# LSH-masked attention and two MLPs on one core: bit rows in place of bucket rows for the mask, a mean row for queries without a match, and a new order of work in a step

**Profiler page.** How to read it: one execution, slowest core, us unless ns; L and a number is a source line. 1 busy time by engine, 2 the same in 40 slices (tenths; PEclk the granted TensorE clock), 3 DMA queues, 4 the chain that set the end, 5 groups by cost and what they waited for, 6 DMA issues and landing times.

```text
span 853.7 us, 10839 instructions
## 1 busy us (share of the span) xinstructions
PE 788.9 (92%) x3777; PEld 654.1 (77%) x3777; DVE 376.1 (44%) x574; ACT 445.1 (52%) x811; POOL 352.8 (41%) x275
## 2 busy tenths in 40 slices
PE   1789888989889968999999999999999999999998
PEld 0578777878778856888888888888888888888886
DVE  3488777868778832222422242223222322232222
ACT  1567677767767723444544454445444444444443
POOL 3211543415434426444444444444444444444442
PEclk9899999999999988999999999999999999999999
DMA  4645548565585313333333233333333433343321
GB/s 122 173 122 148 125 126 206 130 166 123 131 220 150 110 38 102 99 99 99 90 95 90 96 99 99 99 92 93 91 94 99 148 99 97 91 138 95 98 88 50
DMA packets 50230, 96.72 MB, mean 113 GB/s; under 512 B 9216, under 2 KB 11264, under 8 KB 50176
## 3 DMA queue, kind: packets, MB, share of 16 engines
q1 hardware_dynamic: 50176, 96.03, 41.0%
HBM read 62.92 MB, written 3.19 MB: 77 GB/s over the span
## 4 chain that ended last, share of the span: by engine, by line
PE 74%; issue 6%; DVE 5%; DMA 4%; ACT 4%; SPq 4%; POOL 3%; ACTq 0%; POOLq 0%; DVEq 0%
PE ring L735 31%; PE ring L759 8%; PE trans L759 7%; PE ring L757 7%; PE trans L757 7%; PE out_acc L718 4%; DMA y_qk<-lo 3%; PE trans L702 3%; PE ring L690 2%; DVE pt_lo L539 2%; PE ring L691 2%; ACT pt_hi L418 1%; ACT probs L410 1%; PE out_acc L670 1%; DVE neg_max L527 1%
## 5 line engine op out<-in xcount | busy, mean ns | idle before, releaser
L332 POOL TENSOR_TENSOR wo_lo<-w_raw,wo_hi 128x512 fp32r<-128x512 f32 x96 | 124.2, 1294 | 292.8 <-ACT wo_hi L440 292.8
L735 PE MATMUL ring<-x_hi,wi_hi 128*128 128x512 f32 x384 | 152.8, 398 | 6.1 <-POOL x_lo L322 3.4
L735 PE MATMUL ring<-x_lo,wi_hi 128*128 128x512 f32 x384 | 152.8, 398 | 0.0
L735 PE MATMUL ring<-x_hi,wi_lo 128*128 128x512 f32 x384 | 152.5, 397 | 0.0
L447 ACT ACTIVATE act_raw<-ring 128x512 f32<-128x512 f32 x96 | 57.3, 597 | 156.4 <-PE ring L735 156.4
L327 POOL TENSOR_TENSOR wi_lo<-w_raw,wi_hi 128x512 fp32r<-128x512 f32 x96 | 124.5, 1297 | 10.8 <-ACT wi_hi L434 10.8
L410 ACT ACTIVATE probs<-ring,neg_max 128x768 f32<-128x768 f32 x96 | 86.2, 898 | 59.9 <-DVE neg_max L527 59.9
L527 DVE TENSOR_REDUCE neg_max<-ring 128x1 f32<-128x768 f32 x96 | 91.3, 951 | 56.7 <-PE ring L691 56.7
L621 DVE SCALAR_TENSOR_TENSOR act_raw<-act_raw,ring 128x512 f32<-128x512 f32 x48 | 33.0, 687 | 160.5 <-ACT act_raw L447 160.5
L618 DVE SCALAR_TENSOR_TENSOR act_raw<-act_raw,s_col 128x512 f32<-128x512 f32 x48 | 38.2, 796 | 147.6 <-ACT act_raw L447 147.6
L539 DVE TENSOR_TENSOR pt_lo<-trans,pt_hi 128x512 fp32r<-128x512 f32 x144 | 93.9, 680 | 6.2 <-ACT pt_hi L418 5.9
(11 more groups left out here) (91 smaller groups left out, 1362.1 us busy)
## 6 DMA issues: line engine op xcount, KB each, us to landing
w_raw<-in_w_in SPq DMA_DIRECT2D x96, 256.0 KB, 2.8
w_raw<-in_w_out SPq DMA_DIRECT2D x96, 256.0 KB, 2.5
raw<-in_qk SPq DMA_DIRECT2D x16, 384.0 KB, 4.0
x_qk<-hi SPq DMA_DIRECT2D x32, 192.0 KB, 4.5
y_qk<-hi SPq DMA_DIRECT2D x32, 192.0 KB, 5.0
y_qk<-lo SPq DMA_DIRECT2D x32, 192.0 KB, 5.1
x_qk<-buckets SPq DMA_DIRECT2D x32, 192.0 KB, 4.0
v_raw<-in_v SPq DMA_DIRECT2D x16, 192.0 KB, 4.2
```

The lines of the kernel that those rows point to most:

```text
L332: g.tensor_tensor(wo_lo[u % 2][:], w_raw[:, (2 * u + 1) % RW], words(wo_hi[u % 2][:]), ALU.subtract).then_inc(wo_lo_done, 1)
L735: m = mm(hid[u % 2], a[u % 2][:, w], c[:, x], start=n == 0, stop=n == 3 * KT - 1)
```

**Starting point.**

- time, median of 3: 853.47 us (851.26 to 859.34)
- profiled execution: 855.66 us, span 853.7 us
- PE busy: 788.9 us (92%)
- DVE / ACT / POOL busy: 376.1 / 445.1 / 352.8 us

**Task.**

```python
def _attn_ref(q, k, v, proj):          # q, k, v: (2, 8, 768, 64), proj: (64, 6), float32
    scale = 1.0 / np.sqrt(D)
    q_bits = (np.einsum('bhsd,dk->bhsk', q, proj) > 0).astype(np.int64)
    k_bits = (np.einsum('bhsd,dk->bhsk', k, proj) > 0).astype(np.int64)
    powers = 2 ** np.arange(n_bits)
    q_bucket = np.sum(q_bits * powers, axis=-1)
    k_bucket = np.sum(k_bits * powers, axis=-1)
    mask = q_bucket[:, :, :, None] == k_bucket[:, :, None, :]
    scores = scale * np.matmul(q, k.transpose(0, 1, 3, 2))
    scores = np.where(mask, scores, -1000000000.0)
    scores = scores - np.max(scores, axis=-1, keepdims=True)
    attn = np.exp(scores)
    attn = attn / (np.sum(attn, axis=-1, keepdims=True) + 1e-09)
    return np.matmul(attn, v)

x = attn_out.transpose(0, 2, 1, 3).reshape(1536, 512)
h = x @ w_in1                       # 512 -> 2048
x = (s * relu(h) ** 2 + b) @ w_out1 # 2048 -> 512
h = x @ w_in2
out = (h * clip(h + 3, 0, 6) / 6) @ w_out2
```

**Change tried.**

- The 64 bucket rows become 12 bit rows for queries and 12 for keys: the hash products with both signs of the projection, compared on VectorE against a threshold and weighted (queries -2^33 per set bit, keys 1). The signs on ScalarE, the pattern matmul and the building of the pattern go. The first score product contracts 76 rows in place of 128; the DMA places 12 rows in place of 64.
- A query with no key in its bucket is found by its row maximum; its weight becomes 1/768 times the sum of the values, which comes from two more columns per block (`BW` = 130 in place of 128: ones in `pt_hi`, zeros in `pt_lo`) of the value products, and is added by two more GpSimd operations per pair of heads. The flags and the sum `den + 1e-9` are GpSimd's.
- The loads and the placing of `hi` and `lo` come earlier in the DMA queue's order, the bits by themselves later.
- The first half of the output accumulator is read by ScalarE, in place of VectorE.
- In a step, ScalarE has the roundings of unit i-3 ahead of the exponential of unit i, and VectorE the remainders of unit i-3 ahead of the row maximum of unit i.
- The MLPs' first unit waits for the first four pairs of heads in place of seven, and the last pairs' work on GpSimd stands at other places between the weights' splits.

```diff
-UNLIKE = 2.0 ** 60
+MASKED = 1e9
+PENALTY = 2.0 ** 33
-ZR = 2 * BITS
+KROW = 32
+ZR = KROW + 2 * BITS
+XR = HD + 2 * BITS
+BW = P + 2
+OW = QT * BW
...
-        pt_hi = sb("pt_hi", [P, QT * QT, P], F32R)
-        pt_lo = sb("pt_lo", [P, QT * QT, P], F32R)
+        pt_hi = sb("pt_hi", [P, QT * QT, BW], F32R)
+        pt_lo = sb("pt_lo", [P, QT * QT, BW], F32R)
...
             for h in range(NH):
-                if h >= 2:
-                    bring_together(h - 2)
-                if h + 1 < NH:
-                    place(h + 1)
-                    place_buckets(h + 1)
-                if h >= 1:
-                    spread_inverses(h - 1)
                 if h + 3 < NH:
                     load_raw(h + 3)
                 if h + 1 < NH:
                     load_v(h + 1)
+                    place(h + 1)
+                if h >= 2:
+                    bring_together(h - 2)
+                if h + 1 < NH:
+                    place_bits(h + 1)
+                if h >= 1:
+                    spread_inverses(h - 1)
...
+            def flags(h):
+                at = slice(h * QT, (h + 1) * QT)
+                pool.wait_ge(max_done, (h + 1) * QT)
+                g.tensor_scalar(alike[:, at], neg_max[:, at], MASKED, 1.0, ALU.is_lt, ALU.mult
+                                ).then_inc(alike_done, 1)
+                g.tensor_scalar(inv[:, h, 1], neg_max[:, at], MASKED, 1.0 / SEQ, ALU.is_ge, ALU.mult
+                                ).then_inc(flags_done, 1)
+                pool.wait_ge(exp_done, (h + 1) * QT)
+                g.tensor_scalar(denom[:, at], den[:, at], 1e-9, 1.0, ALU.add, ALU.mult).then_inc(denom_done, 1)
...
+            def mean_of_values(pair):
+                to = rest[:].rearrange("r (t p) -> r t p", p=BW)[:, :, 0:P]
+                rows = inv_rows[:].rearrange("r w (p t) -> r w t p", t=QT)
+                g.tensor_scalar(to, rows[:, 1], even[pair % 2][:, P:P + 1], 1.0, ALU.mult, ALU.mult
+                                ).then_inc(mean_done, 1)
+
+            def add_mean(pair):
+                pool.wait_ge(norm_done, pair + 1)
+                pool.wait_ge(mean_done, pair + 1)
+                sums = even[pair % 2][:].rearrange("r (t p) -> r t p", p=BW)[:, :, 0:P]
+                means = rest[:].rearrange("r (t p) -> r t p", p=BW)[:, :, 0:P]
+                g.tensor_tensor(sums, sums, means, ALU.add).then_inc(whole_done, 1)
...
-            def hash_signs(h, c):
-                act.wait_ge(z_ready, 2 * h + c + 1)
-                if h:
-                    act.wait_ge(match_ready, 2 * (h - 1) + c + 1)
-                sc.activation(signs[:, c * HALF:(c + 1) * HALF], out_acc[0:ZR], ACT.Sign, bias=minus_tiny[0:ZR]
-                              ).then_inc(signs_done, 1)
...
+            def read_first_half(h):
+                act.wait_ge(pv_ready, 2 * h + 1)
...
+                sc.activation(home(h)[:, 0:OW // 2], out_acc[:, 0:OW // 2], ACT.Copy).then_inc(c0_read, 1)
...
             split_high(0)
-            hash_signs(0, 0)
-            hash_signs(0, 1)
             split_high(1)
-            for i in range(NU + LAG + 1):
+            for i in range(NU + QT):
                 h, t = divmod(i, QT)
-                if i in (2, 3):
-                    hash_signs(1, i - 2)
-                if t == 5 and h + 2 < NH:
-                    hash_signs(h + 2, 0)
-                if t == 0 and h and h + 1 < NH:
-                    hash_signs(h + 1, 1)
+                if t == 3 and h:
+                    read_first_half(h - 1)
+                if LAG < i <= NU + LAG:
+                    for n in groups_of(i - LAG - 1):
+                        turned_high(n)
                 if i < NU:
                     exponential(i)
-                if LAG <= i < NU + LAG:
-                    for n in groups_of(i - LAG):
-                        turned_high(n)
                 if t == (2 if h else 4) and h + 2 < NH:
                     split_high(h + 2)
...
-            def match_buckets(h, c):
-                dve.wait_ge(match_ready, 2 * h + c + 1)
+            def hash_bits(h, c):
+                dve.wait_ge(z_ready, 2 * h + c + 1)
                 if h:
-                    dve.wait_ge(buckets_placed[(h - 1) % 2], ((h - 1) // 2 + 1) * 32)
-                vec.tensor_scalar(buckets[:, c * HALF:(c + 1) * HALF], out_acc, threshold[:], weight[:], ALU.is_gt,
-                                  ALU.mult).then_inc(buckets_done, 1)
+                    dve.wait_ge(bits_placed[(h - 1) % 2], ((h - 1) // 2 + 1) * 32)
+                vec.tensor_scalar(bits[:, c * HALF:(c + 1) * HALF], out_acc[0:ZR, 0:HALF], threshold[:], weight[:],
+                                  ALU.is_gt, ALU.mult).then_inc(bits_done, 1)
...
             for i in range(NU + QT):
                 h, t = divmod(i, QT)
                 if i in (3, 4):
-                    match_buckets(1, i - 3)
+                    hash_bits(1, i - 3)
+                if t == 0 and h and h + 1 < NH:
+                    hash_bits(h + 1, 0)
                 if t == 1 and h and h + 1 < NH:
-                    match_buckets(h + 1, 1)
-                if t == 3 and h:
-                    read_out(2 * h - 2)
+                    hash_bits(h + 1, 1)
                 if t == 5 and h:
-                    read_out(2 * h - 1)
-                if i < NU:
-                    row_max(i)
-                if t == 0 and h and h + 1 < NH:
-                    match_buckets(h + 1, 0)
+                    read_second_half(h - 1)
                 if LAG < i <= NU + LAG:
                     for n in groups_of(i - LAG - 1):
                         turned_low(n)
-                if t == 1 and h:
-                    inverses(h - 1)
+                if i < NU:
+                    row_max(i)
+                if t == 2 and h:
+                    reciprocals(h - 1)
...
-            def match(h, c):
-                pe.wait_ge(signs_done, 2 * h + 2)
-                if c:
-                    pe.wait_ge(buckets_done, 2 * h + 1)
-                mm(out_acc, pattern[:], signs[:, c * HALF:(c + 1) * HALF], start=True, stop=True
-                   ).then_inc(match_ready, 1)
...
                 if net == 0 and f == 0:
-                    pe.wait_ge(x_lo_done, NH // 2 if blk else NH // 2 - 1)
+                    pe.wait_ge(x_lo_done, NH // 2 if blk else KT)
```

More of the change, by code:

```diff
@@ L82, in build @@
         lo = sb("lo", [P, SEQ], F32R)
-        signs = sb("signs", [ZR, SEQ], F32R)
-        buckets = sb("buckets", [P, SEQ], F32R)
-        x_qk = sbs(2, "x_qk", [P, 2, SEQ], F32R)
+        bits = sb("bits", [ZR, SEQ], F32R)
+        x_qk = sbs(2, "x_qk", [XR, 2, SEQ], F32R)
         y_qk = sbs(2, "y_qk", [P, 2, SEQ], F32R)
@@ L99, in build @@
         denom = sb("denom", [P, NU])
-        inv = sb("inv", [P, NU])
+        raw_inv = sb("raw_inv", [P, NU])
+        alike = sb("alike", [P, NU])
+        inv = sb("inv", [P, NH, 2, QT])
         ident = sb("ident", [P, P])
-        below = sb("below", [P, P])
         q_scale = sb("q_scale", [P, 1])
         proj_raw = sb("proj_raw", [P, BITS])
[L105 to L112, removed]
+        proj_w = sb("proj_w", [P, 2, P], F32R)
+        threshold = sb("threshold", [ZR, 1])
+        weight = sb("weight", [ZR, 1])
         w_raw = sb("w_raw", [P, RW, 512])
@@ L207, in place, with place_bits @@
                 sp.dma_start(words(y[top, 1]), words(lo[bottom])).then_inc(placed, 16)
[L209 to L213, removed]
+            def place_bits(h):
+                x, placed, rows = x_qk[h % 2], bits_placed[h % 2], slice(HD, XR)
+                sp.wait_ge(bits_done, 2 * h + 2)
+                sp.dma_start(words(x[rows, 0]), words(bits[0:2 * BITS])).then_inc(placed, 16)
+                sp.dma_start(words(x[rows, 1]), words(bits[KROW:ZR])).then_inc(placed, 16)
             def spread_inverses(h):
                 sp.wait_ge(inv_done, h + 1)
-                sp.dma_start(inv_dram[h].rearrange("(p t) -> p t", t=QT), inv[:, h * QT:(h + 1) * QT]
-                             ).then_inc(inv_stored, 16)
+                sp.dma_start(inv_dram[h].rearrange("w (p t) -> p w t", t=QT), inv[:, h]).then_inc(inv_stored, 16)
                 sp.wait_ge(inv_stored, h * 16 + 16)
                 if h >= 2:
-                    sp.wait_ge(norm_done, h // 2)
-                sp.dma_start(inv_rows[own(h)], inv_dram[h].partition_broadcast(HD)).then_inc(inv_placed, 16)
+                    sp.wait_ge(mean_done, h // 2)
+                sp.dma_start(inv_rows[own(h)].rearrange("p w n -> p (w n)"),
+                             inv_dram[h].rearrange("w n -> (w n)").partition_broadcast(HD)).then_inc(inv_placed, 16)
             def bring_together(h):
-                sp.wait_ge(out_read, 2 * h + 2)
+                sp.wait_ge(c0_read, h + 1)
+                sp.wait_ge(c1_read, h + 1)
                 pair = h // 2
@@ L321, in x_low @@
                 cols = pair_cols(pair)
-                g.tensor_tensor(x_lo[:, cols], even[pair % 2][:], words(x_hi[:, cols]), ALU.subtract
```

(113 more changed lines are left out.)

122 lines of the change are left out of this document (45 added, 77 removed).

**Estimate beforehand.** The prediction took a serial loop between VectorE and ScalarE to bound the attention: 853 us before, +95 for the loop, -5 for the start, 943, taken as 940 us for overlap; 8 in 10 between 900 and 965.

**After the run.** The kernel now needs 8.6% more time.

The changed kernel takes 928.46 us (median of 4 runs, 927.37 to 928.68) against 854.46 us for the kernel before, a ratio of 1.0858 (95% interval 1.0804 to 1.0912): 74 us slower.

A forecast was written before the change was run, and what follows sets the result against it.

The forecast's parts named there:

- That a loop closes, and where: Attention: VectorE's remainders before the maximum close one serial chain per step of maximum, exponential, roundings, last remainder; before, it spanned two steps.
- The length of a step: Attention chain: maximum 0.96, exponential 0.90, roundings and remainders 1.57 on average, plus handoffs: 3.5 us a step, 21 a head.
- ScalarE's other work in the loop: Attention, per head: split 0.84, values 0.53, accumulator read 0.55 and x_hi 0.4 also lie in the loop: 2.3 us.
- The sum: Whole kernel: 853 + 95 for the loop - 5 for the start = 943 us, taken as 940.
- the two terms: Attention: 21 us a head of steps plus 2.3 us of ScalarE's other work, 23.3 us; 95 steps last 369 us, +95.
- The 3 us taken off for overlap: Whole kernel: 943 us lowered to 940, as consecutive operations overlap slightly.
- The start: Before the first exponential: an estimated 5 us of the 23.7 saved, as the pattern isn't built.
- The MLPs: After the attention: the MLPs stay as they were, no change in time.
- What the change removed no longer counts: Attention: signs and pattern matmuls, with 14.3 us of TensorE waits, bring nothing, since TensorE now has slack.
- what it would be worth without the loop: Rival: loop hidden, TensorE still bounds; loses 12, 14 and 5 us, ends at 823 us; faster by over 1%: 0.07.
- GpSimd's extra work has room: GpSimd: its additional operations fit in its idle time; no time was added for them.

**Why the prediction was right.**

The prediction was 940 us, slower with a chance of 0.90, in a range of 900 to 965; the kernel took 928.46 us against 854.46 (ratio 1.0858). The main cause is the one that was forecast: on VectorE the remainders of unit i-3 now stand ahead of the maximum of unit i. They need ScalarE's roundings of unit i-3, which stand behind the exponential of unit i-1, which needs the maximum of unit i-1. So maximum, exponential, roundings and last remainder run strictly one after the other. The changed kernel with nothing but the maximum put first again took 861.91 us, 66.6 us less; the kernel before with nothing but the remainders put first took 921.24 us.

- **That a loop closes, and where.** Right. Opened at its other joint, by rounding one unit earlier on ScalarE with VectorE's new order kept, the kernel took 866.81 us. A spare copy of 0.34 us behind each exponential cost 22.3 us in the changed kernel and 9.2 us in the kernel before, although ScalarE idles 162.4 us before the changed kernel's exponentials. Idle time inside a loop isn't slack. The Trainium skill, "PSUM — Partial Sum Buffer", section "Engine vs sequencer instructions", says that the queues of ScalarE, VectorE and GpSimd are strictly first in, first out; the traces agree: in 96 steps ScalarE never started a rounding ahead of the exponential that its program has in front of it, though in the changed kernel the roundings waited only 0.5 us in all for TensorE's transposes.
- **The length of a step.** Forecast 3.5 us on average, measured 3.10 with one group and 3.70 with two, 3.40 on average. The forecast added busy times and handoffs; in the trace neighbours on one engine overlap by about 0.1 us (exponential to rounding 0.89 + rounding to remainder 0.62 + remainder to maximum 0.61 + maximum to exponential 0.98 = 3.10).
- **ScalarE's other work in the loop.** Forecast 2.3 us a head, measured 1.9: the steps that hold it are 0.73 us (split of raw rows), 0.39 (read of the accumulator), 0.41 (values) and, in every other head from the fifth on, 0.73 (x_hi, the rounding of the attention's output) longer than 3.10 or 3.70. With the read moved to VectorE its step fell from 4.22 to 3.83 us. The forecast said that ScalarE's own order is the old one; that holds for exponentials and roundings, but the split, the values and x_hi moved from behind the roundings to ahead of them, and the read came over from VectorE; only so are they in the loop. In the kernel before with nothing but the remainders put first, where it stands behind them, the step that holds the split stayed at 3.10 us.
- **The sum.** Together the two terms made 95 steps 348 us long where 369 us were forecast, and 274 us they took before: 21 us too long, 15 of them in the fourteen heads between (22.2 us each in place of 23.3), 5 to 6 in the first and the last, where some of the work is missing. The sum of 943 us was off by less, 14.5 us, because other things went the other way: 3.2 us behind the last exponential, and the rest between one execution and another. The 3 us taken off for overlap were too few. One small slip, 1.57 us as the average of 1.27 and 1.9 (it is 1.59), does not change the 3.5.
- **The start.** Forecast 5 us shorter, measured 5.6: the first exponential comes at 18.1 us in place of 23.7.
- **The MLPs.** Forecast unchanged; from the last exponential to the end it is 559.4 us against 556.2, 3.2 us more.
- **What the change removed no longer counts.** Right for the changed kernel, and the forecast of what it would be worth without the loop (823 us) was near: with the maximum first and the DMA queue's wait out of the way the kernel took 819.02 us. That this is for the forecast's reasons (12 us of pattern matmuls, 14 us of waits, 5 us of start) isn't shown: it took an edit to the queue that the forecast did not have, and which alone brings the kernel before to 848.44 us. But putting the maximum first alone gives 861.91 us, 6 us above the kernel before. A second wait lay under the loop: the DMA queue waits for GpSimd's mean of the values before it may place the next head's parts, and ScalarE stood 31.1 us for it. The forecast had said that GpSimd's extra work has room. It has by its busy share (43%), but its chain of sum, normalisation and mean delays the queue. In the changed kernel that costs nothing, since moving the transfer that waits (the inverses' rows) one head later left the time at 927.90 us.

Busy shares would have told none of this. The Trainium skill, "Perfetto Trace Analysis", section "Identifying the Most-Contended Engine", says to find the engine with the highest occupancy and to work on that one first, and to judge TensorE by the arithmetic it does and the busy share of its weight loads rather than of its matmuls. Here TensorE leads in either kernel by weight loads (77% and 73% of the span) and by matmuls (92% and 88%), with ScalarE next (52% and 47%), and it is not what sets the changed kernel's step: the maximum, which waits for TensorE's scores, waited for them 0.0 us between 40 and 385 us.

**What to carry to other kernels.**

In a software pipeline, write down each engine's order and follow the waits once around: if an operation's wait leads back to the same operation one step earlier, the step is at least the sum of the chain, whatever the busy shares say; the old order here led back two steps earlier. Swapping two instructions on one engine can close such a loop, so test a reordering by itself before judging what was bundled with it. With the DMA queue's transfer of the inverses moved one head later in all three, the kernel before takes 848 us, the changed kernel with the loop open 819 and with it closed 928: the change carried gains of 29 us and a loss of 109. Where a loop can't be avoided, put an engine's other work where the engine waits in it: the split of the raw rows cost nothing behind the rounding and 0.73 us ahead of it. A queue that issues in order is an engine like the others: put a transfer that waits for a late producer behind those that others wait for.

**What the runs showed that was not expected.**

- One wait hid another. The queue's wait for GpSimd is worth 0.6 us with the loop closed (928.46 to 927.90), 42.9 us with it open (861.91 to 819.02, with the maximum put first; more than the 31.1 us of ScalarE's idle time in the trace), and 41.2 us (866.81 to 825.58) where the loop is opened on ScalarE's side.
- TensorE's granted clock differs too, as a mean over the attention: 0.92 between 20 and 360 us in the changed kernel, 0.93 between 20 and 300 us with the maximum put first alone, 0.99 between 20 and 260 us with the inverses' transfer moved as well. How much of the 42.9 us is the clock's wasn't separated. TensorE's busy time grew from 788.9 to 813.3 us in the changed kernel, with fewer matmuls; the clock alone doesn't explain this, since with the maximum put first the same matmuls took 785.6 us at nearly the same clock. What does stays open.
- Of an operation's 0.34 us on ScalarE the loop pays 0.23 to 0.24, and of the read's 0.49 us it pays 0.39.
